# Keys turned on VectorE and passed through device memory instead of being transposed by TensorE

## What was changed

For chunks from the 7th on (index 6 and above), the transposes on TensorE and the copy on ScalarE are gone. VectorE turns the scaled keys in 32x32 blocks into the free decay buffer, one DMA writes that 256 KB to a scratch in device memory, and four DMAs read it back into `k_row` so that whole token rows come together. The order in which SyncE issues its transfers changes (`load_keys` now stands ahead of `move_rows`), and some steps take a later place in the plan.

```diff
-        beside = {("gate", LAG - 1): [("kt", A)],
-                  ("proj", FT1 - LAG): [("a", Bc)],
+        beside = {("proj", FT1 - LAG): [("a", Bc)],
...
-                  ("proj2", 2): [("sc", Bc), ("kt", Bc)] + inverses(Cc),
-                  ("proj2", 3): [("out", Bc), ("upd", Bc), ("state", Bc), ("x", Bc)],
+                  ("proj2", 2): [("sc", Bc)] + inverses(Cc),
+                  ("proj2", 4): [("out", Bc), ("upd", Bc), ("state", Bc), ("x", Bc)],
...
-                  ("proj2", 6): [("sc", Cc), ("kt", Cc)] + inverses(An),
-                  ("proj2", 7): [("out", Cc), ("upd", Cc), ("state", Cc), ("x", Cc)],
+                  ("proj2", 6): [("sc", Cc)] + inverses(An),
+                  ("proj2", 8): [("out", Cc), ("upd", Cc), ("state", Cc), ("x", Cc)],
                   ("z", 11): [("qk", An)]}
...   # window 0
-                      ("proj2", 8): [("sc", Cc), ("kt", Cc)] + inverses(An),
-                      ("proj2", 10): [("out", Cc), ("upd", Cc), ("state", Cc), ("x", Cc)],
-                      ("proj2", 11): [("qk", An)]}
+                      ("proj2", 8): [("sc", Cc)] + inverses(An),
+                      ("proj2", 11): [("out", Cc), ("upd", Cc), ("state", Cc), ("x", Cc), ("qk", An)]}
...
+            def send_keys(n):
+
+                if n >= EARLY and has_update(n):
+                    m = updates_before(n) - KT_EARLY
+                    sp.wait_ge(keys_turned, m + 1)
+                    sp.wait_ge(krow_moved, 16 * NQ * m)
+                    sp.dma_start(key_blocks[:, :], decay[n % 2][:, :]).then_inc(keys_out, 16)
+
+            def fetch_keys(n):
+
+                if n >= EARLY and has_update(n):
+                    m = updates_before(n) - KT_EARLY
+                    sp.wait_ge(u_done, updates_before(n))
+                    sp.wait_ge(keys_out, 16 * (m + 1))
+                    for i in range(NQ):
+                        held = key_blocks.rearrange("(j t) (p i c) -> i t p j c", j=NQ, i=NQ, c=Q)[i]
+                        to = k_row[i * Q:(i + 1) * Q, :].rearrange("t (p j c) -> t p j c", p=NP, j=NQ)
+                        sp.dma_start(to, held).then_inc(krow_moved, 16)
...
                 load_values(n)
+                send_keys(n)
+                if n + 1 < NCHUNK:
+                    load_keys(n + 1)
+                fetch_keys(n)
                 if n % (NCH // NW) == (AHEAD + 2) % (NCH // NW):
                     move_rows((n - AHEAD - 2) // (NCH // NW))
-                if n + 1 < NCHUNK:
-                    load_keys(n + 1)
...   # VectorE, end of the step qk
+                            if has_update(n):
+
+                                dve.wait_ge(hats_done, n + 1)
+                                nc.vector.transpose(keys[:, :], k_hat(n)[:, :]).then_inc(keys_turned, 1)
...   # TensorE
             def turn_keys(g, n):
-                if has_update(n):
+                if n < EARLY and has_update(n):
...
-                    pe.wait_ge(krow_copied, updates_before(n) + 1)
+                    pe.wait_ge(krow_copied, copies_before(n + 1))
+                    pe.wait_ge(krow_moved, moves_before(n + 1))
```

More of the change, by code:

```diff
@@ L205, in gated_attention_conv_mlp_kernel @@
         ident = sb("ident", [P, P])
+        key_blocks = nc.dram_tensor("key_blocks", [P, NP * P], F32, kind="Internal").ap()
         small_t = sb("small_t", [P, NSM])
@@ L328, in gated_attention_conv_mlp_kernel @@
         krow_copied = sem("krow_copied")
+        keys_turned = sem("keys_turned")
+        keys_out = sem("keys_out")
+        krow_moved = sem("krow_moved")
         u_done = sem("u_done")
@@ L371, in updates_before, with copies_before, moves_before @@
             return (n // NCH) * NUP + n % NCH
+        KT_EARLY = updates_before(EARLY)
+        def copies_before(n):
+            return min(updates_before(n), KT_EARLY)
+        def moves_before(n):
+            return 16 * NQ * max(updates_before(n) - KT_EARLY, 0)
         def sums_through(n):
@@ L667, in run @@
                             dve.wait_ge(hats_done, n - 1)
+                            dve.wait_ge(keys_out, moves_before(n - 1) // NQ)
                         if n < EARLY:
@@ L691, in run @@
                             before = u - 2 if u <= AHEAD + 1 else u - 1
-                            if before >= 0 and has_update(before):
+                            if before >= EARLY:
+                                dve.wait_ge(scores_done, 2 * before + 2)
+                                dve.wait_ge(keys_turned, updates_before(before + 1) - KT_EARLY)
+                            elif before >= 0 and has_update(before):
                                 dve.wait_ge(krow_turned, updates_before(before) + 1)
@@ L842, in turn_keys @@
             def turn_keys(g, n):
-                if has_update(n):
+                if n < EARLY and has_update(n):
                     pe.wait_ge(hats_done, n + 1)
[L846 to L849, removed]
+                    if n == AHEAD + 1:
                         pe.wait_ge(centred, CT * (F2 // CW))
```

## What the kernel has to compute

```python
# q, k, v, alpha: (4, 8, 768, 48)
for t in range(S):
    state = alpha[:, :, t, :, None] * state + np.einsum('bhd,bhe->bhde', k[:, :, t], v[:, :, t])
    y[:, :, t] = np.einsum('bhd,bhde->bhe', q[:, :, t], state)
x = np.ascontiguousarray(y.transpose(0, 2, 1, 3)).reshape(B, S, H * D)      # (4, 768, 384)

h = np.maximum(x @ w_in, 0.0)                                               # d_ff 1024
conv_out = sum over k of conv_w[k] * h shifted by k - 1 along the sequence
x = h * sigmoid(conv_out) @ w_out

xn = (x - mean) / sqrt(var + 1e-6) * g_ln
out = x + np.maximum(xn @ w_ch1, 0.0) @ w_ch2                               # hidden 1536
```

## Where the time went without the edit

| quantity | value |
|---|---|
| median of the timed runs | 647.95 us |
| the profiled execution: its own time | 650.28 us |
| its span in the trace | 648.5 us |
| TensorE busy (matmul) | 627.7 us, 97% |
| VectorE busy | 519.2 us, 80% |
| ScalarE busy | 228.6 us, 35% |
| chain that ended last | TensorE 78%, VectorE 15%, issue 3%, ScalarE 2%, DMA 1% |
| VectorE busy, window stretch 285 to 361 us | 66.90 of 76.00 us |
| TensorE busy, the same stretch | 75.89 of 76.00 us |
| granted TensorE clock over the span | 0.994 |

### One profiled run, no edit

One profiled execution on the slowest core, in us unless ns is written; L12 is line 12 of the kernel. 1 busy time (PEld: TensorE's weight loads), 2 busy tenths in 40 slices (PEclk: granted clock), 3 DMA queues, 4 the chain that ended last, 5 costly groups with the idle time before them and its releaser, 6 DMA issues.

```text
span 648.5 us, 12754 instructions
## 1 busy us (share of the span) xinstructions
PE 627.7 (97%) x5077; PEld 600.4 (93%) x5077; DVE 519.2 (80%) x965; ACT 228.6 (35%) x452; POOL 82.6 (13%) x111
## 2 busy tenths in 40 slices
PE   6898999889999999999999999999999999999998
PEld 6787899789999999999999999999999999999897
DVE  6989866988988899779988899779997899239513
ACT  1555443244322542234322443215422343215310
POOL 1750244200001000010001000010000100010001
PEclk8999999989999999999999999999999999999999
DMA  8970035230262212630153202640135201110021
GB/s 219 308 208 11 2 73 112 73 98 4 54 146 65 65 38 37 160 99 1 43 107 98 86 15 47 154 116 2 38 59 150 85 2 23 29 37 1 6 32 37
DMA packets 123237, 47.65 MB, mean 73 GB/s; under 512 B 86799, under 2 KB 122410, under 8 KB 123178
## 3 DMA queue, kind: packets, MB, share of 16 engines
q1 hardware_dynamic: 113696, 34.23, 23.7%
q10 hardware_dynamic: 9482, 12.60, 5.5%
HBM read 37.37 MB, written 4.72 MB: 65 GB/s over the span
## 4 chain that ended last, share of the span: by engine, by line
PE 78%; DVE 15%; issue 3%; ACT 2%; DMA 1%; SPq 0%; ACTq 0%; DVEq 0%
PE bank L959 8%; PE bank L965 8%; PE bank L960 8%; PE bank L993 7%; PE bank L989 7%; PE bank L988 7%; DVE cv L737 4%; PE bank L939 4%; PE bank L838 4%; PE bank L944 4%; PE bank L940 3%; PE bank L869 3%; PE bank L918 3%; PE bank L920 3%; PE bank L919 3%
## 5 line engine op out<-in xcount | busy, mean ns | idle before, releaser
L604 ACT ACTIVATE g_hi<-bank 128x384 fp32r<-128x384 f32 x96 | 47.5, 495 | 171.5 <-PE bank L965 171.5
L959 PE MATMUL bank<-x_hi,w_ch_hi 128*128 128x384 f32 x288 | 100.1, 348 | 1.3 <-ACT x_hi L596 1.3
L960 PE MATMUL bank<-x_hi,w_ch_lo 128*128 128x384 f32 x288 | 96.4, 335 | 0.0
L772 DVE SCALAR_TENSOR_TENSOR g_lo<-bank,g_hi 128x384 fp32r<-128x384 f32 x96 | 52.0, 542 | 54.1 <-ACT g_hi L604 53.5
L737 DVE SCALAR_TENSOR_TENSOR cv<-h,small_t,cv 128x384 f32<-128x384 f32 x128 | 78.2, 615 | 21.0 <-ACT cv L588 14.0
L988 PE MATMUL bank<-w_ch_hi,g_hi 128*128 128x384 f32 x264 | 88.4, 335 | 0.0
L989 PE MATMUL bank<-w_ch_lo,g_hi 128*128 128x384 f32 x264 | 88.2, 334 | 0.0
L523 POOL TENSOR_SCALAR_AFFINE_SELECT sc<-sc 128x512 f32<-128x512 f32 x48 | 30.9, 667 | 372.7 <-ACT sc L564 372.7
L698 DVE RECIPROCAL k_main<-decay 128x128 f32<-128x128 f32 x88 | 75.4, 910 | 2.4 <-PE bank L838 1.4
L939 PE MATMUL bank<-g_hi,w_out_hi 128*128 128x384 f32 x192 | 66.9, 348 | 3.1 <-DVE g_hi L748 2.6
L918 PE MATMUL bank<-xt_hi,w_in_hi 128*128 128x386 f32 x192 | 66.0, 344 | 2.1 <-ACT h L582 2.1
(11 more groups left out here) (116 smaller groups left out, 1133.1 us busy)
## 6 DMA issues: line engine op xcount, KB each, us to landing
a_in<-in_alpha_dram SPq DMA_DIRECT2D x72, 96.0 KB, 2.3
q_in<-in_q_dram SPq DMA_DIRECT2D x72, 96.0 KB, 2.5
k_in<-in_k_dram SPq DMA_DIRECT2D x72, 96.0 KB, 2.4
loaded<-in_moe_w_ch_dram ACTq DMA_DIRECT2D x12, 384.0 KB, 5.9
scratch<-scratch SPq DMA_DIRECT2D x128, 36.0 KB, 2.0
out_dram<-scratch ACTq DMA_DIRECT2D x24, 192.0 KB, 2.5
v_in<-in_v_dram SPq DMA_DIRECT2D x22, 192.0 KB, 2.8
loaded<-in_moe_w_in_dram ACTq DMA_DIRECT2D x6, 256.0 KB, 5.7
```

Of the source, the lines that this page charges most:

```text
L959: pe.matmul(dst, hi[:, wcols], x2_hi[:, c, :], start=c == 0, stop=False)
L960: pe.matmul(dst, lo[:, wcols], x2_hi[:, c, :], start=False, stop=False)
```

## Measured

Slower: a run takes 5.2% more time than it did.

The kernel with the change takes 681.61 us, the median of 4 runs (680.98 to 683.51), against 647.85 us for the kernel before (the median of 4 runs, one more than stood behind the 647.95 us given ahead): a ratio of 1.0523 with a 95% interval of 1.0498 to 1.0548. That is 33.8 us slower, and far above the forecast of 660 us.

The account below looks back on a forecast made before the run. It took TensorE as nearly always busy, with window ends bound by a chain through VectorE and ScalarE: 648 - 5.3 + 5.7 + 4.7 + 7.5 + 1.0 = 661.6 us, lowered to 660 us for unseen slack, range 649 to 671.

Parts of the forecast that it names:

- TensorE's transposes: Later chunks: each four transposes removed save up to 0.59 us; nine of 15 chunks counted, 5.3 us gained.
- The extra turn at window ends: Ends of windows 1 to 5: VectorE's fourth block turn, about 1.09 us, makes each about 1.15 us later, 5.7 us lost.
- Window 0: End of window 0: update, state, x and `qk` all stand after the last `proj2`, about 4.7 us lost.
- The queue: SyncE: late `move_rows` delays alpha, VectorE stands 5 us or more, about half hidden; 7.5 us lost in windows 1, 3, 5, 1 us in 2, 4.

## Review

### Why the prediction was wrong

The main cause of the 33.8 us is that the turned keys pass through SyncE's single queue. With only the writing and the reading back of the keys left out, and the rest of the change kept, the kernel took 659.1 instead of 681.6 us: 22.5 us are theirs. With the same transfers issued by GpSimd it took 664.9 us, so 16.7 us hang on the queue and not on the traffic. SyncE first waits for the keys that VectorE turns, with all later loads behind that wait, and then has 27.6 us of transfers to issue without a gap (342.11 to 369.67 us in window 3). What stands at the end comes too late: in windows 1, 3 and 5 VectorE stands 7.1 to 8.6 us for alpha, TensorE, which waits for VectorE, 4.35 to 5.40 us, and then it loses clock. These three windows are 23.8 us longer. Of the rest, 6.0 us lie in window 0, 5.05 of them from the place of its last update in the plan, and the extra turn on VectorE takes a share.

The Trainium skill, page "DMA: Bandwidth & Descriptors", section "Anatomy of one DMA — SWDGE (gpsimd) path", says that DMA engines don't wait on semaphores and that such a wait happens on the issuing sequencer ahead of dispatch. This case's trace agrees: behind its wait for the turned keys SyncE issued nothing until 342.11 us, though the q load that stood there had its buffer free from 338.65 us on. The same page's "Rules for kernel authors" says that spreading transfers over issuing engines gives no bandwidth and only saves issue time. With the keys on GpSimd the same bytes went out and the kernel took 16.7 us less. The time that SyncE was held at its wait went along with its issue time: in windows 1, 3 and 5 the q load that opens the stretch was issued 3.7 to 4.0 us earlier, of which issuing the write explains about 0.4 us, so the saving is not issue time alone.

Point by point:

- **TensorE's transposes, 5.3 us gained (nine chunks of fifteen at 0.59 us).** No run shows this gain. With VectorE's turn present in both, windows 1 to 5 took 378.7 us with the transposes kept and 379.1 us with the transposes gone and no keys moved, where eight chunks at 0.59 us should have given 4.7 us less. TensorE was busy 2.4 us less and idle 2.9 us more. Why it stood longer was not isolated; some steps had also moved in the plan. Windows 2 and 4 came out 0.99 and 0.88 us longer where the prediction's terms add up to 1.06 us, but by luck: the turn alone made them 0.5 and 0.7 us longer, and with no keys moved they were still 0.7 and 1.4 us longer. To count nothing for the six chunks that stand first in a window (A) was right: window 6, where only such a chunk has an update, took 69.4 us before and after.
- **The extra turn at window ends, 5.7 us lost.** The place was right, the price too high: the turn of the scaled keys takes 0.71 us, not the 1.09 us of the turn of the loaded keys. Added alone to the kernel before, for fifteen chunks, it cost 4.7 us by the medians, and 2.2 us in windows 1 to 5 of the profiled execution.
- **Window 0, 4.7 us lost.** The place was right; measured were 6.0 us, 5.05 of them from the plan. I saw the late `qk` and residual step, but not that TensorE also stands 4.21 us ahead of the last `proj2`: before the change, outputs and update filled the time in which VectorE inverts decays.
- **The queue, 7.5 us lost in windows 1, 3 and 5 and 1 us in 2 and 4. This is the step that failed, in its size.** The way was right: in window 3 `move_rows` ended 17.9 us after the end of `qk` (forecast about 18), and alpha landed at 364.0 us, 22 us after it (forecast 21 to 24). Too small was what followed. I took VectorE to stand for "5 us or more" and half of that to be hidden, 2.5 us in each window. In windows 1, 3 and 5 it stood 8.15, 7.10 and 8.61 us and TensorE 4.88, 4.35 and 5.40 us, and the granted clock of these windows was 0.92, 0.98 and 0.96. In these windows TensorE's idle time grew by 17.8 us and its busy time by 6.0 us. Windows 1 to 5 together took 402.2 us with the keys in SyncE's queue and 379.1 us with no keys moved: 23 us where the forecast had 8.5. Slack hid no share of the delay but a nearly fixed amount: 2.75 to 3.3 us of each of these three stands, and 2.6 and 3.2 us of the two that TensorE felt (3.9 and 4.4 us) with the keys on GpSimd; the most it hid was 3.8 of 4.3 us, with no keys moved.
- **Not seen at all: a second load was as late as the first.** With alpha issued ahead of `move_rows` the kernel still took 680.7 us, since TensorE then waited 17.2 us for the turned keys. The prediction spoke of alpha alone; had alpha been in time, its sum would have missed the time just the same.

### What to carry to other kernels

Before work is moved from a compute engine to an issuing engine, add up what that engine has to issue between the moment a transfer becomes ready and the moment its result is used, all transfers behind it included. Count too how long the new transfer's wait holds back loads that were free to go. Four transposes on TensorE of 0.59 us in all became about 3 us of issuing (0.35 for the writing and 2.60 for the reading back) in a queue that then ran for 27.6 us without a gap. When a late load is moved ahead and the time stays, look for the next one in the same queue before giving up the theory. A stand that outlasts the slack is paid whole beyond it, and on TensorE it is paid again in clock. And a sum that comes out right doesn't show that its parts are: two windows fitted the forecast to 0.2 us although the gain on TensorE was missing.

### What the runs showed of the hardware

- A block turn of 128x512 float32 on VectorE depends on how it is laid out: 711 ns with both sides dense (L762), 1,058 to 1,112 ns where the same amount is gathered and spread by groups (L707). The four transposes on TensorE took 0.59 us for the same data, and the copy of their result by ScalarE another 0.6 us. The Trainium skill, page "VectorE: DVE Perf Modes", section "The three transpose paths", gives VectorE 311 ns and TensorE 390 ns for a 128x128 bf16 tile; here, with four float32 tiles in a row, TensorE without the copy was the quicker.
- Issuing a transfer on SyncE took 0.39 to 0.46 us for the loads of q and k in window 3, and mostly 0.56 to 0.64 us for `move_rows` and for the reading back of the keys. Landing took 2.0 us (`move_rows`, median) and 2.6 us (keys); issued one after the other, the sixteen transfers of `move_rows` held the queue for 10.8 us.
- After stands of 4.35 us (window 3) and 4.88 us (window 1) matmuls of 128x384 followed each other at 0.32 us instead of 0.17 to 0.18, with the granted clock at 0.66 over 367 to 372 us and 0.50 over 209 to 214 us. The Trainium skill, page "TensorE: Matmul & The Clock Gate", section "Part 1: The HAM clock gate", gives two levels, 1.2 and 2.4 GHz; the trace agrees, as the spacing nearly doubles and has no step between them that lasts.
